# Experts' stage: GpSimd issues the coming tile's gather ahead of its wait for a result, and the runs' conditions are nested

**Trace summary.** How to read it: one execution, slowest core, us unless ns; L and a number is a source line. 1 busy time by engine, 2 the same in 40 slices (tenths; PEclk the granted TensorE clock), 3 DMA queues, 4 the chain that set the end, 5 groups by cost and what they waited for, 6 DMA issues and landing times. The chain is left out here.

```text
span 1150.7 us, 19503 instructions
## 1 busy us (share of the span) xinstructions
PE 1062.8 (92%) x6798; PEld 837.1 (73%) x6798; DVE 680.7 (59%) x1516; ACT 621.2 (54%) x1306; POOL 82.4 (7%) x133
## 2 busy tenths in 40 slices
PE   5779999999999999999999999999558989999995
PEld 2346666666665899899999998999547777777774
DVE  6976767777778886656666566566451362422320
ACT  4777767767676776655555556555151352422311
POOL 0000000000000000000101001010221211212211
PEclk8999999999999999999999999999779999999998
DMA  6782252432513520000000000000192181211110
GB/s 171 242 259 58 53 166 53 129 102 61 146 32 106 173 75 29 28 1 28 28 29 28 1 28 2 28 1 1 38 339 88 40 313 37 83 59 36 42 46 23
DMA packets 103441, 92.09 MB, mean 80 GB/s; under 512 B 63432, under 2 KB 75208, under 8 KB 103336
## 3 DMA queue, kind: packets, MB, share of 16 engines
q1 hardware_dynamic: 98152, 79.40, 22.5%
q0 software_dynamic: 4144, 10.92, 2.9%
q10 hardware_dynamic: 1056, 0.61, 0.2%
HBM read 66.11 MB, written 25.73 MB: 80 GB/s over the span
## 5 line engine op out<-in xcount | busy, mean ns | idle before, releaser
L539 ACT ACTIVATE at_prob<-at_neg,at_negmax 128x576 f32<-128x576 f32 (+1 forms) x160 | 124.5, 778 | 51.8 <-DVE at_negmax L617 42.7
L945 PE MATMUL score<-dl_xt_hi,dl_win_hi 128*128 128x384 f32 x384 | 132.5, 345 | 0.0
L1091 ACT ACTIVATE dl_val<-score 128x384 f32<-128x384 f32 x96 | 47.1, 491 | 153.1 <-PE score L945 152.5
L945 PE MATMUL score<-dl_xt_hi,dl_win_lo 128*128 128x384 f32 x384 | 129.2, 336 | 0.0
L945 PE MATMUL score<-dl_xt_lo,dl_win_hi 128*128 128x384 f32 x384 | 129.0, 336 | 0.0
L1174 DVE SCALAR_TENSOR_TENSOR dl_sq<-dl_sq,dl_val 128x384 f32<-128x384 f32 x96 | 53.6, 558 | 125.1 <-ACT dl_sq L1093 124.9
L617 DVE CUSTOM_DVE_ANT_0 at_neg<-score,at_bias 128x576 f32<-128x576 f32 (+1 forms) x160 | 113.9, 748 | 5.5 <-PE score L369 5.1
L384 PE MATMUL o_acc<-at_prob_t,at_v_nat 128*64 128x512 f32 (+1 forms) x320 | 85.7, 616 | 0.6 <-DVE at_o_sb L645 0.6
L1612 DVE TENSOR_TENSOR ex_ht_lo<-ex_ht_ps,ex_ht_hi 128x512 fp32r<-128x512 f32 x42 | 27.1, 686 | 98.5 <-ACT ex_ht_hi L1568 98.5
L377 PEld LDWEIGHTS pt_b<-id_sb,at_prob 128*128 128x128 f32 (+1 forms) x320 | 32.4, 141 | 62.5 <-issue 48.7
L1335 POOL DMA_INDIRECT slot_dram<-slot_rows,slot_i x18 | 18.3, 1014 | 808.7 <-DVE slot_i L1255 805.0
(11 more groups left out here) (192 smaller groups left out, 2545.1 us busy)
## 6 DMA issues: line engine op xcount, KB each, us to landing
ex_raw<-in_moe_w SPq DMA_DIRECT2D x20, 1024.0 KB, 6.3
bias_dram<-at_rows_sb SPq DMA_DIRECT2D x36, 288.0 KB, 2.5
at_bias<-bias_dram SPq DMA_DIRECT2D x3, 2304.0 KB, 9.5
at_v_nat<-in_v SPq DMA_DIRECT2D x16, 288.0 KB, 3.3
dl_x_nat<-x_dram SPq DMA_DIRECT2D x18, 256.0 KB, 3.1
x_dram<-dl_x_sb SPq DMA_DIRECT2D x6, 768.0 KB, 3.5
at_k_nat<-in_k SPq DMA_DIRECT2D x32, 128.0 KB, 2.5
at_q_nat<-in_q SPq DMA_DIRECT2D x32, 128.0 KB, 2.5
```

The lines of the kernel that those rows point to most:

```text
L539: nc.scalar.activation(prob[n % 2][0:m, c, :], neg[c][n % 2][0:m, :], ACT.Exp, bias=negmax[c][n % 2][0:m, 0:1], scale=-1.0, accum_out=tota ...
L945: last = nc.tensor.matmul(h_ps[m % NHB][:, 0:CN], w[f // KT][:, k, fc], x[c % 2][:, k, :], start=k == 0 and n == 0, stop=k == KT - 1 and n ...
L1091: nc.scalar.activation(val[m % 2][:, :], h, ACT.Square).then_inc(act_step, 1)
```

**Timings so far.**

- time, median of 3 runs: 1152.79 us (1151.6 to 1155.6)
- profiled execution: 1152.5 us, span 1150.7 us
- TensorE matmul (PE) busy: 1062.8 us, 92%
- TensorE weight load (PEld) busy: 837.1 us, 73%
- VectorE (DVE) / ScalarE (ACT) busy: 59% / 54%
- GpSimd (POOL) busy: 82.4 us, 7%

**Task.**

```python
logits = x @ w_gate                      # [2304, 8]
expert_idx = np.argmax(logits, axis=1)
gate_w = probs[np.arange(N), expert_idx]
for e in range(8):
    mask = expert_idx == e
    if not mask.any():
        continue
    h = np.maximum(x[mask] @ w1[e], 0.0)         # 512 -> 1024
    out[mask] = gate_w[mask, None] * (h @ w2[e])  # 1024 -> 512
```

**Change tried.** GpSimd's loop body now waits for the transposes of tile i+1, issues the gather of tile i+2, stores tile i-1 and then fills the row numbers and gates for tile i; before, it stored tile i at the end of the body, ahead of the next wait and gather. The last store stands behind the loop. On TensorE, ScalarE and VectorE (`tiles_of`) the condition of run r+1 now stands inside that of run r, instead of eight conditions one after the other; run 0 has none, and the number of tiles is loaded at the start.

```diff
--- before.py
+++ after.py
@@ -1410,17 +1410,24 @@
 
         def tiles_of(engine, first_tile, next_tile):
 
+
             runs = runs_of(engine)
-            for r in range(NE):
-                with engine.If(runs > r):
-                    start = engine.value_load(ctl[0:1, r:r + 1], min_val=r, max_val=TILES - 1) if r else 0
-                    end = engine.value_load(ctl[0:1, r + 1:r + 2], min_val=r + 1, max_val=TILES)
-                    first_tile(r, start, runs)
-                    with engine.If(end > start + 1):
-                        with engine.Fori(start + 1, end) as i:
-                            next_tile(r, i)
-                    engine.sem_inc(passed, 1)
-            return runs, engine.value_load(ctl[0:1, NE:NE + 1], min_val=1, max_val=TILES)
+            tiles = engine.value_load(ctl[0:1, NE:NE + 1], min_val=1, max_val=TILES)
+
+            def run(r):
+                start = engine.value_load(ctl[0:1, r:r + 1], min_val=r, max_val=TILES - 1) if r else 0
+                end = engine.value_load(ctl[0:1, r + 1:r + 2], min_val=r + 1, max_val=TILES)
+                first_tile(r, start, runs)
+                with engine.If(end > start + 1):
+                    with engine.Fori(start + 1, end) as i:
+                        next_tile(r, i)
+                if r + 1 < NE:
+                    with engine.If(runs > r + 1):
+                        run(r + 1)
+                engine.sem_inc(passed, 1)
+
+            run(0)
+            return runs, tiles
 
         with nc.Block() as block:
             @block.sync
@@ -1461,26 +1468,39 @@
                     nc.gpsimd.indirect_dma_start(x_sb[:, :], None, x2_dram,
                                                  bass.IndirectOffsetOnAxis(ap=rows_g[:, 0:1], axis=0)).then_inc(gathered, 16)
 
+                def entries(i):
+
+                    n = column(i)
+                    nc.gpsimd.tensor_copy(rows_s[:, :], slots_sb[:, bass.ds(n, 1), 0]).then_inc(rows_s_set, 1)
+                    nc.gpsimd.tensor_copy(gate_s[:, :], slots_sb[:, bass.ds(n, 1), 1].bitcast(F32)).then_inc(rows_s_set, 1)
+                    pool.wait_ge(rows_s_set, 2 * i + 2)
+
+                def store(i):
+                    pool.wait_ge(y_ready, i + 2)
+                    pool.sem_inc(passed, 1)
+                    nc.gpsimd.indirect_dma_start(out, bass.IndirectOffsetOnAxis(ap=rows_s[:, 0:1], axis=0), y_sb[:, :], None,
+                                                 bounds_check=TOK - 1, oob_is_err=False).then_inc(stored, 16)
+
                 tiles = pool.value_load(ctl[0:1, NE:NE + 1], min_val=1, max_val=TILES)
                 gather(0)
                 pool.wait_ge(x_turned, 1)
                 gather(1)
-                with pool.Fori(0, tiles) as i:
-                    pool.wait_ge(x_turned, i + 2)
-                    pool.wait_ge(gathered, 16 * i + 32)
-                    pool.sem_inc(passed, 1)
-                    gather(i + 2)
-                    with pool.If(i > 0):
+                entries(0)
+                pool.wait_ge(x_turned, 2)
+                pool.wait_ge(gathered, 32)
+                pool.sem_inc(passed, 1)
+                gather(2)
+                with pool.If(tiles > 1):
+                    with pool.Fori(1, tiles) as i:
+                        pool.wait_ge(x_turned, i + 2)
+                        pool.wait_ge(gathered, 16 * i + 32)
+                        pool.sem_inc(passed, 1)
+                        gather(i + 2)
+                        store(i - 1)
                         pool.wait_ge(stored, 16 * i)
                         pool.sem_inc(passed, 1)
-                    n = column(i)
-                    nc.gpsimd.tensor_copy(rows_s[:, :], slots_sb[:, bass.ds(n, 1), 0]).then_inc(rows_s_set, 1)
-                    nc.gpsimd.tensor_copy(gate_s[:, :], slots_sb[:, bass.ds(n, 1), 1].bitcast(F32)).then_inc(rows_s_set, 1)
-                    pool.wait_ge(rows_s_set, 2 * i + 2)
-                    pool.wait_ge(y_ready, i + 2)
-                    pool.sem_inc(passed, 1)
-                    nc.gpsimd.indirect_dma_start(out, bass.IndirectOffsetOnAxis(ap=rows_s[:, 0:1], axis=0), y_sb[:, :], None,
-                                                 bounds_check=TOK - 1, oob_is_err=False).then_inc(stored, 16)
+                        entries(i)
+                store(tiles - 1)
                 pool.wait_ge(gathered, 16 * tiles + 32)
                 pool.wait_ge(stored, 16 * tiles)
                 pool.sem_inc(passed, 1)
```

**Estimate beforehand.** TensorE was taken to set the pace in the experts' stage, waiting only for the gathered tile. Waits 18.7, restarts 3 and the end 3.5 us made about 25 us off 1152.8: 1127.5 us, range 1122 to 1133.

**Effect.** Faster: a run takes 2.3% less time than it did.

The kernel after takes 1127.55 us (median of 4 runs, 1126.92 to 1128.63) against 1152.41 us for the kernel before in the same comparison (4 runs): a ratio of 0.9772, 95% interval 0.9755 to 0.979. The profiled execution of after has a span of 1125.8 us, 24.9 us less than the 1150.7 us of before.

A forecast was written before the change was run, and what follows sets the result against it.

The forecast's parts named there:

- the waits on the gather go: Experts' stage: with the gather issued ahead of the second product, TensorE's 19 waits on the gathered tile vanish, 18.7 us.
- restarting: TensorE's array restarting behind each of the 19 waits, not counted in the waits row: about 0.15 us each, 3 us in all.
- the gather would come in time also beside the weight transfers: Experts' stage: the gather lands before TensorE needs it even where the transfer is slower beside the weights.
- there is slack of several microseconds elsewhere: Experts' stage: the earlier-issued gather lands several microseconds before TensorE needs it.
- the end gives 3.5 us: End of TensorE's program: nesting and the earlier count load return about 1.5 us idle plus part of the slow clock.
- keeps its place: The loop's first gather, met by TensorE at 864.84 us, was to stay where it was and keep its wait.
- The rival: Nested conditions make TensorE fetch code at each run's start: some 28 us lost against 25 won, about 1156 us; slower 0.02.

**Why the prediction was right.**

The kernel takes 1127.55 us, 24.9 us less than before by the medians, and 1127.5 us was forecast, with a range of 1122 to 1133 us. The main cause is the place of GpSimd's gather: it used to be issued behind the wait for the tile's result, 9.9 us after the transposes that free the buffer (1055.22 to 1065.10 us), and TensorE, which had nothing else to do, stood for it 19 times, 18.7 us in all; now it is issued 2.6 us after them, and one wait of 2.2 us remains. With GpSimd's new order alone the kernel took 1135.16 us, a ratio of 0.9812 (the kernel before took 1155.6 us in that comparison), and with the whole change but the store put back ahead of the gather the ratio was 0.9934, with 19 waits of 19.3 us. The second cause is the nesting: alone it gave 1148.45 us in that comparison, a ratio of 0.9949, and the waits show it at the end of TensorE's program only.

Point by point:

- That the waits on the gather go, 18.7 us, and about 3 us of restarting with them: 21.7 us were forecast for the steps, 19.9 us were measured (257.24 us to 237.36 us over 19 steps). An undisturbed step fell from about 13.3 to 12.25 us, of which about 0.85 us was the wait, so the restart was rather 0.2 us than 0.15 us each. Where all those waits do go, with GpSimd's wait for the store moved behind the coming gather, the 19 steps took 233.0 us, 24.2 us less than before. So the claim, had it held everywhere, was worth 24.2 us and not 21.7 us: besides the restarts, about 1 us in all, the prediction left out the slow clock behind the 2.50 us wait of the kernel before (0.72 over 6.2 us, some 1.6 us of a step of 14.85 us). What was left out made the forecast too low, and the wait that stayed, with the clock behind it, made it too high; that 19.9 us came near 21.7 us is in part luck.
- That the gather would come in time also beside the weight transfers failed. One wait of 2.2 us stayed, and the clock fell behind it, so that two steps were 4.0 us longer together than the others. The reason was not foreseen: behind the gather GpSimd now stores a tile and waits until the store has landed, and beside the weights that wait took 5.7 us (2.6 us in an undisturbed step), so the next gather's issue began 6.9 us after the buffer's transposes instead of 2.6 us. With the wait moved behind the coming gather it began after 3.6 us and no wait was left; the ratio was 0.9727 in one comparison and 0.9745 in another, against 0.9772 and 0.9773 for the kernel after.
- That there is slack of several microseconds elsewhere is right: with the gather's issue put off by 4.1 us, TensorE waited in no undisturbed step, but beside the weights it waited twice, 2.8 and 3.8 us, instead of once.
- That the end gives 3.5 us was too low: it gave 5.5 us. Of the 3.5 us idle time before the last transposes, 3.0 us went and not 1.5 us, and then the granted clock stayed at 1.00, so the last product took 5.7 us instead of 8.2 us: another 2.5 us. What it stood for is the passing of unneeded conditions: with flat conditions and the count loaded early 3.3 us remained, where the same conditions with the count loaded last stood 3.5 us in one version and 4.1 us in another; with two of the three passed conditions left out, and their runs' programs with them, none did, though the last product then still took 7.4 us. The load of the count is at most 0.8 us. The 5.5 us itself is read from single executions: from the last transposes of x to the end it is 14.5 to 14.9 us in seven nested ones and 16.1 us in two others, where the clock fell ahead of the last product; with all three conditions passed on every engine it is 20.1 to 20.6 us. The Trainium skill has a rule for this in "Runtime: NRT & Kernel Launch", section "Instruction fetch mechanics": a taken branch to an instruction outside the small window that has been fetched stops the engine until a page is fetched by DMA. The traces here don't settle whether that is what TensorE stood for: the instruction queues move pages within the last idle time of the kernel before, and also at the end of the kernel after, where TensorE stands for 0.5 us only; whether a fetch or the branches themselves fill the time was not measured.
- That the gather which TensorE meets at 864.84 us, that of the third tile, keeps its place is right: its transposes begin 33.8 us after the load of the row table before and 34.2 us in the kernel after. That it keeps its wait doesn't hold in the profiled execution (2.39 us before, 0.94 us after), but in a second one of the same kernel after the wait was 2.28 us, so the difference is one between executions.
- The rival, instruction fetches of the nested program at the start of each run, found no row in the trace: after 866 us TensorE has two waits on issue, 1.3 and 0.5 us, both at the end.

The two sizes that were off, 1.8 us too much for the steps and 2 us too little for the end, cancel; the sum was closer than its terms, and that is luck.

What the clock adds is the less certain part. Idle times of 3.5 and 4.1 us before the last transposes were followed by a last product of 8.2 and 7.6 us, at a granted clock of 0.50 at first; 2.2 us in the middle of the stage by a clock of 0.72 over 6.2 us; 0.5 and 1.3 us at the end of the kernel after left the clock at 1.00. In between it goes either way. A wait of 2.39 us for the third tile's gather left the clock of the kernel before at its higher level, and one of 2.49 us did not in another version; before the last product the clock fell behind 1.5, 1.6, 1.8 and 2.2 us in four versions (7.3 to 7.4 us for the product) and stayed up behind 1.6 us in a fifth (5.75 us). So one idle time of 1.5 to 2.5 us can't be priced by these runs; a fall behind one of them cost about 1.6 us of TensorE's time each time. "TensorE: Matmul & The Clock Gate" of the Trainium skill, in Part 1 on the HAM clock gate, tells of the two levels, 1.2 GHz and 2.4 GHz; the traces agree, the matmuls start 0.43 us apart at the one and 0.23 us apart at the other.

**What to carry to other kernels.**

An engine that issues transfers goes through its program in order, so each of its waits also delays every issue behind it: put the issue whose buffer comes free first ahead of the wait that ends last, and look again at what then stands ahead of it, here the landing of the store. Before pricing such a move, add to the idle time what the clock takes behind it; here 3.0 us less of idle time gave 5.5 us.
Where loops stand in run-time conditions, make the common case pass as few of them as can be: nested conditions leave with one jump what flat ones leave with one each.

**What was not expected of the hardware.**

- The price of passing flat conditions is not even: three of them made 3.3 to 4.1 us of idle time on TensorE before its last transposes, one made none that can be seen there.
- Where the clock fell behind a short idle time before the last product, the product took 7.3 to 7.4 us instead of 5.7 us, whether the idle time was 1.5 or 2.2 us; and behind 1.6 us it fell in one version and not in another.
- GpSimd's own small steps are slow at times: a copy of 128 row numbers took 1.4 us instead of 0.18 us, and the issue of a gather 2.2 to 2.8 us instead of 1.0 us. The DMA traffic alone does not slow them. While the weights came in at about 400 GB/s and VectorE stood idle, a copy took 0.18 us (835.12 us) and an issue 1.00 us (836.14 us); with no transfer under way, but VectorE splitting weights, a copy took 1.31 us and ended with the split. Kernel after, the issue and the copy as windows (columns as above), then the split and the copy in the timeline:

```profile
836.14:837.14 1.00, 0.00 (x0) 0.00 (x0) 0.00 (x0) 0.00 (x0) 1.00 (x1) 0.50 1.05 408
913.60:914.91 1.31, 1.31 (x10) 1.10 (x8) 1.31 (x2) 1.22 (x1) 1.31 (x2) 1.00 0.00 0
```

```profile
912.57 2.29 DVE L1632 TENSOR_TENSOR ex_w_lo<-ex_raw,ex_w_hi 128x2048 fp32r<-128x2048 f32 x1 [1.00 <-ACT ex_w_hi L1577]
...
913.60 1.31 POOL L1474 COPY ex_rows_s<-ex_slots_sb 128x1 int32 x1 [2.63 <-DMA out<-ex_y_sb,ex_rows_s]
```

The gather's issue of 2.22 us beside the weights (933.64 us) likewise began during such splits. This is read from the traces; no version was run with the splits elsewhere.

- Holding back the second weights' load shortened the first gather from 7.0 to 5.3 us, but the first product started no earlier after the gather's issue (9.53 us against 9.60 us) until the order of the splits was changed as well (7.53 us).
